# A fused attention and two-layer kernel on one Trainium2 core: the products by sevens begin one group of chunks earlier, and ScalarE applies the gate while it rounds

### What is the reference?

```python
x = attention(q, k, v)          # windowed, 2 x 8 heads, 768 positions, D = 64
x = x.transpose(0, 2, 1, 3).reshape(1536, 512)

r = np.maximum(x @ moe_w_in, 0.0)        # first layer, 512 -> 2048 -> 512
x = (s * (r * r) + b) @ moe_w_out        # s and b: the gate, one number each

r = np.maximum(x @ moe2_w_in, 0.0)       # second layer, the same sizes, no gate
return (r * r) @ moe2_w_out
```

### What was edited?

The sevens begin with the last group of round 2, the first layer's last (SEVENS is round 2, LAST_PLAIN is group 3), so that the opening is in that group and two pairs of chunks of it are worked in periods. The work ahead of the opening moves to steps 1 to 11 of round 2, and the sums T of round 3 are made as those of later rounds are. In the periods of the gated group ScalarE rounds s * square + b to the high part in one operation, and VectorE makes that value again in float32 (into g_f32) and subtracts the high part; plain steps keep the gate on VectorE. The loads of the second layer's last group of weights wait for the pairs' sums and parts. In the diff renamings and the semaphore counts that follow from them are left out.

```diff
+    SEVENS = L2 - 1
+    LAST_PLAIN = 3
+    EARLY = (NG - LAST_PLAIN) * 2
     assert HP == 4 and D == 64 and KC == 4 and NG == 4 and T == 1536 and TPS == 6 and B == 2
...
         def rounds_left(eng, step, period):
-            for g in range(1, NG):
-                group(step, L2 - 1, g)
+            for g in range(1, LAST_PLAIN):
+                group(step, SEVENS, g)
+            for g in range(LAST_PLAIN, NG):
+                for q in range(2):
+                    period(SEVENS, g, q)
             for u in range(L2, NROUNDS):
...
         def is_opening(u, g, q):
-            return u == L2 and is_first(g) and q == 0
+            return u == SEVENS and isinstance(g, int) and g == LAST_PLAIN and q == 0
+        def starts(u, g, q):
+            return is_opening(u, g, q) or u > SEVENS and is_first(g) and q == 0
+        def is_gated(u, g, q, pairs=0):
+            return u == SEVENS or u == L2 and pairs < 0 and is_first(g) and q == 0
         def pair_of(u, g, q):
-            return PAIRS * (u - L2) + 2 * g + q
+            return PAIRS * (u - L2) + 2 * g + q + EARLY
...
-            if u == L2:
-                group_of = g + (q + pairs) // 2
+            group_of = (g + (q + pairs) // 2) - (NG if u == SEVENS else 0)
+            if u == L2 or u == SEVENS and group_of >= 0:
                 for j in ((2 * (q + pairs)) % 4, (2 * (q + pairs)) % 4 + 1):
...
-            return 4 * (g - 1) + j if u == L2 - 1 and isinstance(g, int) and g else None
+            return PREPARED.get(4 * g + j) if u == SEVENS and isinstance(g, int) else None
+        PREPARED = {1: 1, 3: 2, 4: 3, 6: 4, 7: 5, 9: 6, 11: 7}
+        LAST_PREPARED = 7
...
-            with sp.Fori(0, NG) as g:
+            with sp.Fori(0, LAST_PLAIN) as g:
                 for j in range(4):
-                    sp.wait_ge(win_lo_done, 4 * g + ((L2 - 1) * STEPS + j + 1))
-                    sp.wait_ge(wout_lo_done, 4 * g + ((L2 - 1) * STEPS + j + 1))
+                    sp.wait_ge(win_lo_done, 4 * g + (SEVENS * STEPS + j + 1))
+                    sp.wait_ge(wout_lo_done, 4 * g + (SEVENS * STEPS + j + 1))
+                    load_weights(1, g, j)
+            for g in range(LAST_PLAIN, NG):
+                for j in range(4):
+                    t = pair_of(SEVENS, g, j // 2)
+                    sp.wait_ge(w_sums_done, 4 * t + 4)
+                    sp.wait_ge(wp_lo_done, 3 * t + 3)
+                    sp.wait_ge(wout_lo_done, 4 * g + (SEVENS * STEPS + j + 1))
                     load_weights(1, g, j)
...
                     if not isinstance(x, tuple) and first:
-                        made = 4 * (u - L2) + SUM_ORDER.index(x) + 1
+                        made = 4 * (u - SEVENS) + SUM_ORDER.index(x) + 1
                         pe.wait_ge(t_hi_done, made)
...
                     if isinstance(t, int) and t == 0:
-                        pe.wait_ge(relu_done, STEPS * L2)
+                        pe.wait_ge(relu_done, SEVENS * STEPS + 4 * LAST_PLAIN)
                     elif i == 0:
...
                     prepare(prepared)
-                if not (prepared is not None and prepared == 4 * NG - 5):
+                if prepared != LAST_PREPARED:
                     split_next_win_hi(u, g, j, s)
...
             def prepare(step_number):
-                if step_number in (4, 5):
+                first = 4 * LAST_PLAIN
+                if step_number == 1:
+                    cast_first_row(first, 0)
+                elif step_number == 2:
+                    cast_sums(0, 0)
+                    cast_last(first, 0)
+                elif step_number in (6, 7):
                     act.wait_ge(t_sums_done, 2 * KC)
-                    for x in SUM_ORDER[2 * (step_number - 4):2 * (step_number - 3)]:
-                        cast_sum(L2, x)
-                elif step_number == 8:
-                    act.wait_ge(w_loaded[0], 16 * (NG + 1))
-                    cast_first_row(0, 0)
-                elif step_number == 9:
-                    cast_sums(0, 0)
-                    act.wait_ge(w_loaded[1], 16 * (NG + 1))
-                    cast_last(0, 0)
+                    for x in SUM_ORDER[2 * (step_number - 6):2 * (step_number - 5)]:
+                        cast_sum(SEVENS, x)
...
-            def split_g_hi(s, c):
+            def split_g_hi(s, c, gated=False):
                 act.wait_ge(square_done, s + 1)
                 act.wait_ge(down_done, KC * (s - 1))
-                nc.scalar.copy(g_hi[:, c], square[:, c]).then_inc(g_hi_done, 1)
-            def copy_out(s, k):
-                act.wait_ge(down_done, KC * s + k + 1)
-                act.wait_ge(t_lo_done, 4 * NOUT)
-                nc.scalar.copy(staged[:, k], ps_y[:, k]).then_inc(y_copied[0], 1)
+                if gated:
+                    nc.scalar.activation(g_hi[:, c], square[:, c], ACT.Identity, bias=gate[:, 1:2], scale=gate[:, 0:1]
+                                         ).then_inc(g_hi_done, 1)
+                else:
+                    nc.scalar.copy(g_hi[:, c], square[:, c]).then_inc(g_hi_done, 1)
...
                 opening = is_opening(u, g, q)
-                if u > L2 and is_first(g) and q == 0:
-                    act.wait_ge(t_sums_done, 2 * KC * (u - L2 + 1))
+                if u > SEVENS and is_first(g) and q == 0:
+                    act.wait_ge(t_sums_done, 2 * KC * (u - SEVENS + 1))
                     act.wait_ge(m_done, 7 * t)
...
                     split_wout_hi(s - 2, 0, before)
-                    split_g_hi(s - 1, 1)
+                    split_g_hi(s - 1, 1, is_gated(u, g, q, -1))
                     split_wout_hi(s - 1, 1, before)
...
                 if opening:
-                    act.wait_ge(h_ready, STEPS * L2)
+                    act.wait_ge(h_ready, first_gated)
                 cast_first_row(after, 1 - q)
...
                 squares(s + 1, 1)
-                split_g_hi(s, 0)
+                split_g_hi(s, 0, is_gated(u, g, q))
...
             def prepare(step_number):
-                n = step_number
-                if n < 2:
-                    for b in (2 * n, 2 * n + 1):
-                        gather(L2, b)
-                elif n < 4:
-                    for x in ((T1, T3), (T2, T4))[n - 2]:
-                        sum_x(L2, x)
-                elif n in (5, 6):
-                    for x in SUM_ORDER[2 * (n - 5):2 * (n - 4)]:
-                        split_sum_lo(L2, x)
-                elif n in (7, 8):
-                    for c in range(2):
-                        dve.wait_ge(w_loaded[c], 16 * (NG + 1))
-                    sum_weights(0, 0, (0, 1) if n == 7 else (2, 3))
-                elif n == 9:
-                    first_parts_lo(1, A11, A12, w_raw[:, 0, 0:CT])
-                elif n == 10:
+                n, first = step_number, 4 * LAST_PLAIN
+                if n == 1:
+                    sum_weights(0, first, range(4))
+                elif n == 2:
+                    first_parts_lo(1, A11, A12, w_raw[:, first, 0:CT])
+                elif n == 4:
                     first_parts_lo(2, S1, S4, w_sums)
-                    first_parts_lo(3, A22, A22, w_raw[:, 1, HT:CT])
-                elif n == 11:
+                elif n == 6:
+                    first_parts_lo(3, A22, A22, w_raw[:, first + 1, HT:CT])
                     dve.wait_ge(wp_lo_done, 2)
-                    for c in range(2, 4):
-                        dve.wait_ge(w_loaded[c], 16 * (NG + 1))
-                    sum_weights(1, 2, range(4))
+                    sum_weights(1, first + 2, range(4))
+                if n in (2, 3):
+                    for b in (2 * n - 4, 2 * n - 3):
+                        gather(SEVENS, b)
+                elif n in (4, 5):
+                    for x in ((T1, T3), (T2, T4))[n - 4]:
+                        sum_x(SEVENS, x)
+                elif n in (6, 7):
+                    for x in SUM_ORDER[2 * (n - 6):2 * (n - 5)]:
+                        split_sum_lo(SEVENS, x)
...
-            def split_g_lo(s, c):
+            def split_g_lo(s, c, gated=False):
+                if gated:
+                    gate_lo(s, c)
+                    return
                 dve.wait_ge(g_hi_done, s + 1)
...
                 opening = is_opening(u, g, q)
-                if u > L2 and is_first(g) and q == 0:
+                if u > SEVENS and is_first(g) and q == 0:
                     for x in SUM_ORDER:
...
                     split_wout_lo(s - 2, 0, before)
-                    split_g_lo(s - 1, 1)
+                    split_g_lo(s - 1, 1, is_gated(u, g, q, -1))
                     split_wout_lo(s - 1, 1, before)
...
                             sum_x(u + 1, x)
-                split_g_lo(s, 0)
+                split_g_lo(s, 0, is_gated(u, g, q))
```

More of the change, by code:

```diff
@@ L882, in period @@
                 s = STEPS * u + 4 * g + 2 * q
-                products(u, pair_of(u, g, q), q, is_first(g) and q == 0)
+                products(u, pair_of(u, g, q), q, starts(u, g, q))
```

(5 more changed lines are left out.)

### Where does the old version spend its time?

One profiled execution on the slowest core, in us unless ns is written; L12 is line 12 of the kernel. 1 busy time (PEld: TensorE's weight loads), 2 busy tenths in 40 slices (PEclk: granted clock), 3 DMA queues, 4 the chain that ended last, 5 costly groups with the idle time before them and its releaser, 6 DMA issues.

```text
span 599.4 us, 11695 instructions
## 1 busy us (share of the span) xinstructions
PE 592.4 (99%) x3485; PEld 509.6 (85%) x3485; DVE 433.1 (72%) x931; ACT 378.3 (63%) x769; POOL 297.0 (50%) x228
## 2 busy tenths in 40 slices
PE   8999999999999999999999999999999999999997
PEld 5888888888888888888888889899898989999895
DVE  6878787878778787755663677668876678876664
ACT  5776666666667666654455468575766666775663
POOL 7247555666555565654555354435353442535341
PEclk9999999999999999999999999999999999999999
DMA  6799733223231311023332300000010000100001
GB/s 182 220 270 256 206 112 99 76 65 96 73 91 54 89 53 37 1 76 106 106 102 80 101 2 2 0 0 1 2 72 0 0 2 1 72 0 2 0 0 70
DMA packets 21135, 41.52 MB, mean 69 GB/s; under 512 B 3040, under 2 KB 11488, under 8 KB 21088
## 3 DMA queue, kind: packets, MB, share of 16 engines
q1 hardware_dynamic: 20512, 40.75, 24.1%
q10 hardware_dynamic: 576, 0.20, 0.2%
HBM read 37.80 MB, written 3.15 MB: 68 GB/s over the span
## 4 chain that ended last, share of the span: by engine, by line
PE 96%; DVE 2%; issue 1%; ACT 0%; POOL 0%; DVEq 0%; ACTq 0%; POOLq 0%
PE ps_y L677 15%; PE ps_y L669 14%; PE ps_y L671 14%; PE ps_h L641 7%; PE ps_h L649 7%; PE ps_h L654 7%; PE ps_h L876 4%; PE ps_h L877 4%; PE ps_h L875 4%; PE ps_b L586 3%; PE ps_b L577 2%; PE ps_s L876 2%; PE ps_s L875 2%; PE ps_s L877 2%; PE ps_y L613 1%; PE ps_s L568 1%
## 5 line engine op out<-in xcount | busy, mean ns | idle before, releaser
L669 PE MATMUL ps_y<-g_hi,wout_hi 128*128 128x512 f32 x384 | 150.1, 391 | 0.1
L671 PE MATMUL ps_y<-g_hi,wout_lo 128*128 128x512 f32 x384 | 149.8, 390 | 0.0
L677 PE MATMUL ps_y<-g_lo,wout_hi 128*128 128x512 f32 x384 | 106.1, 397 | 0.0
L1679 POOL TENSOR_TENSOR wout_lo<-w_raw,wout_hi 128x512 fp32r<-128x512 f32 x48 | 64.5, 1343 | 44.8 <-ACT wout_hi L1022 44.8
L1661 POOL TENSOR_TENSOR k_lo<-qk_raw,qk_hi 128x512 fp32r<-128x512 f32 x31 | 46.0, 1483 | 82.1 <-DVE qk_hi L1173 82.1
L669 PEld LDWEIGHTS ps_y<-g_hi,wout_hi 128*128 128x128 f32 x384 | 72.1, 188 | 15.5 <-issue 0.8
L671 PEld LDWEIGHTS ps_y<-g_hi,wout_lo 128*128 128x128 f32 x384 | 72.1, 188 | 14.1
L677 PEld LDWEIGHTS ps_y<-g_lo,wout_hi 128*128 128x128 f32 x384 | 69.9, 188 | 12.8
L1673 POOL TENSOR_TENSOR win_parts<-w_raw,win_parts 128x512 fp32r<-128x512 f32 x48 | 69.7, 1453 | 15.5 <-ACT win_parts L915 12.3
L1459 DVE TENSOR_SCALAR g_hi<-square,gate 128x512 fp32r<-128x512 f32 x48 | 50.8, 1059 | 35.8 <-ACT square L1048 35.0
L1102 ACT ACTIVATE relu<-h_sums 128x512 f32<-128x512 f32 x48 | 30.4, 633 | 58.4 <-DVE h_sums L1543 56.2
(11 more groups left out here) (185 smaller groups left out, 1455.9 us busy)
## 6 DMA issues: line engine op xcount, KB each, us to landing
w_raw<-w_in SPq DMA_DIRECT2D x32, 512.0 KB, 4.5
qk_raw<-qk_in SPq DMA_DIRECT2D x62, 192.0 KB, 3.3
values<-v_in SPq DMA_DIRECT2D x40, 132.0 KB, 2.4
out<-staged SPq DMA_DIRECT2D x12, 256.0 KB, 2.2
qk_raw<-lead_in SPq DMA_DIRECT2D x5, 192.0 KB, 3.0
w_raw<-lead_in SPq DMA_DIRECT2D x4, 192.0 KB, 3.6
qk_raw<-lead_in SPq DMA_DIRECT2D x4, 128.0 KB, 2.7
w_raw<-lead_in SPq DMA_DIRECT2D x4, 128.0 KB, 2.7
```

What stands on the lines that cost most here:

```text
L669: nc.tensor.matmul(ps_y[:, k, 0:n], wout_hi[:, j % 2, k * P:(k + 1) * P], g, start=bank_read is not None, stop=False)
L671: nc.tensor.matmul(ps_y[:, k, 0:n], wout_lo[:, j % 2, k * P:(k + 1) * P], g, start=False, stop=False)
L677: nc.tensor.matmul(ps_y[:, k, 0:n], wout_hi[:, j % 2, k * P:(k + 1) * P], g_lo[:, j % 2, 0:n], start=False, stop=stop).then_inc(down_done, 1)
L1679: nc.gpsimd.tensor_tensor(wout_lo[:, j % 2], raw[:, CT:], wout_hi[:, j % 2], ALU.subtract).then_inc(wout_lo_done, 1)
```

### What were the times without the change?

| | |
|---|---|
| time, median of 3 runs | 601.19 us (601.08 to 601.20) |
| the profiled execution: its time, its span | 601.16 us, 599.4 us |
| PE busy | 592.4 us (99%) |
| PEld busy | 509.6 us (85%) |
| DVE busy | 433.1 us (72%) |
| ACT busy | 378.3 us (63%) |
| POOL busy | 297.0 us (50%) |
| chain that ended last, by engine | PE 96%, DVE 2%, issue 1% |
| granted TensorE clock | 1.00 |

### What was expected?

TensorE was taken to set the time throughout the changed stretch. From 601.19 us, less 0.90 saved on TensorE, plus about 2.4 of its waiting for VectorE's sums, came 602.7 us, range 600.3 to 603.9.

### Faster or slower?

The edit cost 1.1% of the run time.

The changed kernel takes 607.72 us (607.59 to 608.80, 4 runs) beside 601.20 us of the kernel before; the ratio is 1.0111, with a 95% interval of 1.0099 to 1.0122. It is slower by 6.5 us, and the span of the profiled execution grows by the same 6.5 us, from 599.4 to 605.9.

A forecast was written before the change was run, and what follows sets the result against it.

The forecast's parts named there:

- The direction: Whole kernel: slower by over 0.2% given chance 0.55, within 0.2% 0.40, faster by over 0.2% 0.05.
- The saving: TensorE, group of sevens in round 2: two pairs replace four plain steps, 21.76 becomes 20.86 us, at most 0.90 us saved.
- The wait for T2: Transition behind the opening: TensorE's fourth product waits for VectorE's sums T, standing still about 2.4 us, never given back.
- the shorter opening: Opening period: it lacks one chunk's products down, so it is half a step, 2.72 us, shorter.
- the gate's new operations: VectorE around the opening: one new rounding operation of 0.54 us, two before the subtractions, one behind, 1.6 us.
- idle time: VectorE, opening period and the one behind it: idle time takes up about 1.5 of 4.3 us, an estimate.
- 0.4 us to spare: Existing transition: first low part ready at about 424.55, its product starts at 424.94; this 0.4 us margin goes too.
- The preparation: Work ahead of the opening, moved into earlier steps with idle time on VectorE and ScalarE: claimed off TensorE's path.

### Why was the prediction wrong?

The forecast was 602.7 us (range 600.3 to 603.9); 607.72 was measured. The direction was right, the size was not.

**The main cause.** With the opening one group earlier, VectorE has the sums of round 3's tokens to make in the opening period and the one behind it, and it comes too late: TensorE waits 1.57 us for wout_lo (the low part of a chunk's weights down) and 3.76 us for the first of the sums that it needs, T2, and then works some 3.6 us at about half its clock, which costs 1.65 us. With these sums cut to one column each, the changed kernel took 602.28 us, 5.44 us less.

**The saving was right.** Two periods take 20.86 us where four steps take 21.76, before and after: 0.90 us. The sum of all parts bears it out: -0.90, 0.56 us lost in round 2's third step, 1.57, 3.76 and 1.65, and -0.24 us because round 3's second period no longer waits for VectorE (10.65 us before, 10.41 after) make 6.4 us, and 6.5 were measured.

**The wait for T2 was seen, and mis-sized.** The forecast took VectorE as late by its own work alone: 2.72 us for the shorter opening and 1.6 us for the gate's new operations, less some 1.5 us of idle time and 0.4 us to spare, 2.4 us in all. The two waits came to 5.33 us. The step that failed is that VectorE's operations were given the durations they have where GpSimd is quiet. Being late, two of them ran into GpSimd's low parts of the next pair and were held until these ended, 0.98 and 2.17 us longer than the usual 0.69. Those 3.15 us account for the wait for wout_lo and the rest of the wait for T2: with GpSimd's three operations of that period cut to one column the kernel took 604.48 us, 3.24 us less, and TensorE lost 2.24 us to T2 and nothing to wout_lo.

That these 2.24 us are so near to the forecast 2.4 is in part luck. In that run the first low part of the sums (t_lo) began 3.44 us into its period (342.20 against 338.76), 2.33 us later than in the kernel before (423.92 against 422.81), so of the 4.3 us counted some 2.0 were taken up, not 1.5. And there was no 0.4 us to spare: TensorE's product started 0.25 us behind the end of the first low part where it waited for it (342.89 to 343.14), and in the kernel before, where it did not wait, 0.33 us behind it (424.61 to 424.94), which leaves about 0.1.

The trace of the kernel before shows the same holding in a plain step, where it cost TensorE nothing; here the low part of the gated values, g_lo, ends at 264.41, 0.55 us behind GpSimd:

```profile
262.26 1.60 POOL L1679 TENSOR_TENSOR wout_lo<-w_raw,wout_hi 128x512 fp32r<-128x512 f32 x1 [5.05 <-ACT wout_hi L1022]
...
262.75 1.66 DVE L1470 TENSOR_TENSOR g_lo<-g_f,g_hi 128x512 fp32r<-128x512 f32 x1
```

In the periods of the kernel before, GpSimd's operations for a pair fell beside VectorE's combining of the products, which takes one operand from PSUM and was not held. GpSimd's long part and VectorE beside it:

```profile
415.93 2.41 POOL L1710 TENSOR_TENSOR wp_lo<-w_sums,wp_hi 128x1024 fp32r<-128x1024 f32 x1
...
416.83 0.69 DVE L1543 TENSOR_TENSOR h_sums<-ps_h,h_sums 128x512 f32<-128x512 f32 x1 [0.66 <-PE ps_h L877]
```

The Trainium skill, SBUF — State Buffer, section "Who interferes with whom", states the rule: a VectorE instruction with two SBUF inputs contends with a GpSimd instruction that reads SBUF, over a port pair that is an exclusive lock, and the order of issue decides which of the two is blocked; with at most one SBUF input, outside VectorE's two-port modes, there is no contention. The traces here agree: VectorE took 1.67 and 2.86 us behind GpSimd, and 0.69 us with one operand from PSUM; and with the gate left out of that group it was GpSimd, begun 0.34 us behind a subtraction of VectorE (332.22 against 331.88), that took 2.10 us for an operation of 1.30. One row there does not fit the order: VectorE's next subtraction, begun at 332.48, behind GpSimd's, took 0.69 us all the same.

**The clock was left out.** The forecast ended with TensorE's wait and put nothing for what followed. TensorE stood still for 3.60 us, and in a stretch of 3.6 us that begins 1.2 us behind the wait the granted clock was 0.53. With products of zeros made during the wait the clock there was 1.00 and the kernel took 606.96 us; 1.69 us came back in that period, 0.76 at the end, since the next wait was on VectorE again. The Trainium skill, TensorE: Matmul & The Clock Gate, "What's actually happening", says that the throttled state is the default and that activity releases it; these two runs agree.

**The preparation was not off TensorE's path.** The forecast put it there, as work moved into steps with idle time. The first pair's weights' sums, moved to the second step of round 2, went ahead of the gate in VectorE's queue. In the kernel before, the gate's last operation ended 3.17 us ahead of the products that need it (267.02 against 270.19); now the sums took 2.55 us, the gate's float32 value (g_f) 1.51 us in place of 0.53, and TensorE lost 0.56 us. Those 1.51 us, and the 1.51 us of the first sum, whose neighbour takes 0.41, fell beside operations of GpSimd; that these held them is read from the two traces, and no run tried it by itself.

**The gate was a part, not the whole cause.** Without it in that group the kernel took 604.08 us, 3.6 us less than the changed kernel and 2.8 us more than the kernel before.

### What carries over to other kernels?

When work moves earlier in a pipeline, ask what the engines off the path will be doing beside it: an operation's duration holds only beside the neighbour it was measured with, and here a VectorE subtraction of two SBUF tiles ended only behind the GpSimd operation in front of it. Here a saving of 0.90 us (0.15%) on the bounding engine was worth less than the slack it needed; count that slack in each helper's queue, over the new, shorter period, before moving the work. Where TensorE must wait some microseconds, count the slow products behind the wait as well.

### What did the runs show of the hardware that was not expected?

A held operation does not show as idle time: it is shown as busy and long (VectorE's 2.86 us for 0.69, GpSimd's 2.10 for 1.30), so that only its neighbours give it away. VectorE's held subtractions of 128x512 ended 0.55 us behind GpSimd's operation. Behind two waits of TensorE of nearly one length the clock fell once and once not: with GpSimd's parts cut to one column TensorE lost 2.24 us to the wait, and the clock behind it was 0.61 for 3.6 us; with the gate left out it lost 2.33 us, and the clock stayed at 1.00. Executions of one kernel differ in it as well: of the four without the gate two took 604.6 us with a mean clock of 0.997, and two 603.0 and 603.5 us with 1.000 (the trace is of one of these). ScalarE's rounding with scale and bias took 0.80 us where the plain one takes 0.60 to 0.62.
